# The count of further blocks is read before the last block, and the first products of both MLPs are split into a high and a low part

## The diff under test

Four things are changed.

1. POOL raises a new semaphore `s_asked` behind its two gathers of block 0, and DVE waits for it ahead of its first `make_low` of that stretch.
2. PE and DVE read `n_over` ahead of block 7. Their waits for block 7's results (`s_yev`; `s_yout`) go inside the `If`, and PE gets its own again ahead of the u products of the second MLP. DVE's wait for `s_low["sp"]` goes.
3. The two `stay_warm` matmuls over `b_bc` behind the jump go (each shows as two matmul records).
4. In `up(0)`, chunks 0 and 2 first do their six products with `xT_h` (`up_high`), ahead of the wait for `xT_l`, and the three with `xT_l` afterwards (`up_low`). The first chunk of the second MLP is split alike: six products behind `g_xh`, three behind `g_xl`.

```diff
             gather_x(0)
+            pool.sem_inc(s_asked, 1)
...
+            dve.wait_ge(s_asked, 1)
             make_low(dve, first[1])
             move_x(0)
...
             for e in range(E):
+                if e == E - 1:
+                    dve.wait_ge(s_meta, 1)
+                    last = dve.value_load(n_over[0:1, 0:1], min_val=0, max_val=NOV)
...
-            last = dve.value_load(n_over[0:1, 0:1], min_val=0, max_val=NOV)
-            dve.wait_ge(s_low["sp"], 3)
-            dve.wait_ge(s_yout[0], 16 * E)
-            dve.wait_ge(s_yout[1], 16 * E)
             w1_h, w1_l, w2_h, w2_l = slots[1]
             with dve.If(last >= 1):
+                for t in range(2):
+                    dve.wait_ge(s_yout[t], 16 * E)
...
+                early = (0, 2) if e == 0 else ()
+                if early:
+
+                    pe.wait_ge(s_low["w1"], 1)
+                    pe.wait_ge(s_xh, 2)
+                    for f in early:
+                        up_high(f, w1_h, w1_l)
                 pe.wait_ge(s_xl, 2 * e + 2)
...
-                    done = up_matmuls(f, w1_h, w1_l)
+                    done = up_low(f, w1_h) if f in early else up_matmuls(f, w1_h, w1_l)
...
             for e in range(E):
+                if e == E - 1:
+                    pe.wait_ge(s_meta, 1)
+                    last = pe.value_load(n_over[0:1, 0:1], min_val=0, max_val=NOV)
                 up(e)
...
-            pe.wait_ge(s_meta, 1)
-            last = pe.value_load(n_over[0:1, 0:1], min_val=0, max_val=NOV)
-            pe.wait_ge(s_yev, 2 * E)
             w1_h, w1_l, w2_h, w2_l = slots[1]
             with pe.If(last >= 1):
+                pe.wait_ge(s_yev, 2 * E)
...
-            stay_warm(2, b_bc[:, 0:512])
-
...
+                    if n == 0:
+
+                        pe.wait_ge(g_xh, 1)
+                        for k in range(KD):
+                            for w in (w_in_h, w_in_l):
+                                mm(bank[1][:, :], x2T_h[:, k, cols], w[:, k, FH:2 * FH], start=(k == 0 and w is w_in_h),
+                                   stop=False)
                     pe.wait_ge(g_xl, n + 1)
...
+                pe.wait_ge(s_yev, 2 * E)
                 for m0 in range(2 * KH):
```

More of the change, by code:

```diff
@@ L295, in build @@
         s_xin = [sem(f"s_xin{t}") for t in range(2)]
+        s_asked = sem("s_asked")
         s_xt = sem("s_xt")
@@ L1267, in up_matmuls, with up_high, up_low @@
                 return done
+            def up_high(f, w1_h, w1_l):
+                rows = slice(f * P, (f + 1) * P)
+                for k in range(KD):
+                    for w in (w1_h, w1_l):
+                        mm(bank[f // 2][:, (f % 2) * BLK:(f % 2 + 1) * BLK], w[:, k, rows], xT_h[:, k, :],
+                           start=(k == 0 and w is w1_h), stop=False)
+            def up_low(f, w1_h):
+                rows = slice(f * P, (f + 1) * P)
+                for k in range(KD):
+                    done = mm(bank[f // 2][:, (f % 2) * BLK:(f % 2 + 1) * BLK], w1_h[:, k, rows], xT_l[:, k, :],
+                              start=False, stop=(k == KD - 1))
+                return done
             def down_matmuls(k, t, w2_h, w2_l):
@@ L1357, in _ @@
                         transpose_x2(b, c + 1)
+                    cols = slice(c * P, (c + 1) * P)
+                    if n == 0:
+                        pe.wait_ge(g_xh, 1)
+                        for k in range(KD):
+                            for w in (w_in_h, w_in_l):
+                                mm(bank[1][:, :], x2T_h[:, k, cols], w[:, k, FH:2 * FH], start=(k == 0 and w is w_in_h),
+                                   stop=False)
                     pe.wait_ge(g_xl, n + 1)
@@ L1361, in _ @@
                     for k in range(KD):
-                        cols = slice(c * P, (c + 1) * P)
-                        done = three(bank[1 + c % 2][:, :], x2T_h[:, k, cols], x2T_l[:, k, cols],
-                                     w_in_h[:, k, FH:2 * FH], w_in_l[:, k, FH:2 * FH], k, KD - 1)
+                        if n == 0:
+                            done = mm(bank[1][:, :], x2T_l[:, k, cols], w_in_h[:, k, FH:2 * FH], start=False,
+                                      stop=(k == KD - 1))
+                        else:
+                            done = three(bank[1 + c % 2][:, :], x2T_h[:, k, cols], x2T_l[:, k, cols],
+                                         w_in_h[:, k, FH:2 * FH], w_in_l[:, k, FH:2 * FH], k, KD - 1)
                     done.then_inc(g_v, 1)
+                pe.wait_ge(s_yev, 2 * E)
                 for m0 in range(2 * KH):
```

## The program it belongs to

```python
# 1. linear attention with a decaying state, 8 heads of 48
y[t] = r[t] @ (state + u*k[t] v[t]); state = w * state + k[t] v[t]
# 2. mixture of 8 experts, one expert for each token
fresh_e = argmax(x @ w_gate)             # or the expert of the token before
h = maximum(x[b, s] @ w1[e], 0.0)        # w1[e]: 384 x 1024
out[b, s] = p[e] * (h @ w2[e])           # w2[e]: 1024 x 384
# 3. MLP with a spatial gate
h = maximum(x @ w_in, 0.0); u, v = h[..., :512], h[..., 512:]
v_n = (v - mean(v)) / sqrt(var(v) + 1e-6)
v_s = einsum('ts,bsd->btd', w_spatial, v_n) + b_spatial[None, :, None]
return (u * v_s) @ w_out
```

## The kernel as it stood

| | |
|---|---|
| median of 3 runs | 388.02 us (387.37 to 389.53) |
| the profiled execution's own time | 386.37 us |
| its span, first to last instruction | 384.6 us |
| PE busy | 362.9 us, 94% |
| DVE, ACT, POOL busy | 58%, 37%, 27% |
| DMA, mean over the span | 161 GB/s |
| longest waits of PE | 4.9 us (L1122, "issue"), 3.2 us (start), 2.5 us (gather of x), 2.0 us (first v), 1.6 us (xT_l), 0.9 us (x2T_l) |

### Its profile

How to read it: one execution, slowest core, us unless ns; L and a number is a source line. 1 busy time by engine, 2 the same in 40 slices (tenths; PEclk the granted TensorE clock), 3 DMA queues, 4 the chain that set the end, 5 groups by cost and what they waited for, 6 DMA issues and landing times.

```text
span 384.6 us, 6193 instructions
## 1 busy us (share of the span) xinstructions
PE 362.9 (94%) x2515; PEld 347.6 (90%) x2515; DVE 224.4 (58%) x379; ACT 141.6 (37%) x216; POOL 105.2 (27%) x121
## 2 busy tenths in 40 slices
PE   5799999998699999999999999499999999999995
PEld 5799899985699999999999999278999998999995
DVE  6799699637584948596574956058035506505530
ACT  1023233222273736456272435046411326621121
POOL 2697999603110203030110000515700002500000
PEclk9999999999899999999999999899999999999999
DMA  7979999810494867869594510400300020000012
GB/s 233 413 289 348 392 334 333 303 69 21 133 372 148 271 207 285 277 215 341 196 304 156 196 43 20 140 7 3 100 25 1 0 104 20 2 0 2 0 41 84
DMA packets 30800, 61.79 MB, mean 161 GB/s; under 512 B 2417, under 2 KB 17778, under 8 KB 30770
## 3 DMA queue, kind: packets, MB, share of 16 engines
q1 hardware_dynamic: 23762, 48.00, 35.8%
q10 hardware_dynamic: 5216, 7.87, 5.6%
q0 software_dynamic: 1792, 5.51, 4.6%
HBM read 51.33 MB, written 10.03 MB: 160 GB/s over the span
## 4 chain that ended last, share of the span: by engine, by line
PE 90%; DMA 3%; DVE 2%; issue 2%; SPq 1%; ACT 1%; POOL 0%; DVEq 0%; POOLq 0%
PE bank L1250 23%; PE bank L1252 23%; PE bank L1251 23%; PE bank L1176 6%; PE bank L1133 3%; PE bank L1172 2%; PE bank L1156 2%; DMA vN<-v_tok 2%; PE bank L1199 2%; PE bank L1146 1%; PE bank L1258 1%; PE bank L1189 1%; PE bank L1122 1%; DMA x_in<-x_dram,inv 1%; PE bank L1346 1%
## 5 line engine op out<-in xcount | busy, mean ns | idle before, releaser
L1250 PE MATMUL bank<-xT_h,w_h 128*128 128x256 f32 x192 | 55.1, 287 | 1.6 <-DVE xT_l L788 1.6
L396 DVE TENSOR_TENSOR w_l<-raw,w_h 128x1536 fp32r<-128x1536 f32 x29 | 50.4, 1756 | 9.8 <-ACT w_h L391 9.0
L1251 PE MATMUL bank<-xT_l,w_h 128*128 128x256 f32 x192 | 54.9, 286 | 0.0
L1252 PE MATMUL bank<-xT_h,w_l 128*128 128x256 f32 x192 | 54.8, 286 | 0.0
L391 ACT ACTIVATE w_h<-raw 128x1536 fp32r<-128x1536 f32 x32 | 46.8, 1484 | 12.1 <-DVE inv L768 7.7
L571 POOL DMA_INDIRECT x_in<-x_dram,inv x16 | 19.8, 1237 | 107.9 <-PE bank L1258 86.9
L1250 PE MATMUL bank<-w_h,hT_h 128*128 128x384 f32 x128 | 43.4, 339 | 0.0
L1252 PE MATMUL bank<-w_h,hT_l 128*128 128x384 f32 x128 | 42.8, 334 | 0.0
L1251 PE MATMUL bank<-w_l,hT_h 128*128 128x384 f32 x128 | 42.8, 334 | 0.0
L1031 ACT ACTIVATE hT_h<-bank 128x512 fp32r<-128x512 f32 x32 | 19.0, 594 | 59.9 <-PE bank L1252 59.9
L1250 PEld LDWEIGHTS bank<-xT_h,w_h 128*128 128x128 f32 x192 | 37.4, 195 | 1.9 <-DVE xT_l L788 1.9
(11 more groups left out here) (191 smaller groups left out, 809.4 us busy)
## 6 DMA issues: line engine op xcount, KB each, us to landing
raw<-w SPq DMA_DIRECT2D x28, 768.0 KB
vN<-v_tok SPq DMA_DIRECT2D x6, 576.0 KB, 6.6
rT<-r_feat SPq DMA_DIRECT2D x6, 512.0 KB, 7.3
kT<-k_feat SPq DMA_DIRECT2D x6, 512.0 KB, 8.4
kN<-k_tok SPq DMA_DIRECT2D x6, 512.0 KB, 8.6
raw<-w ACTq DMA_DIRECT2D x4, 768.0 KB
y_dram<-y_out SPq DMA_DIRECT2D x16, 192.0 KB, 1.9
rN<-r_tok SPq DMA_DIRECT2D x6, 384.0 KB, 7.2
```

The costliest lines, as they stand in the source:

```text
L396: eng.tensor_tensor(low, raw_of(n), high.bitcast(F32), ALU.subtract).then_inc(s_low[kind], 1)
L1250: mm(dst, left_h, right_h, start=(k == 0), stop=False)
L1251: mm(dst, left_h, right_l, start=False, stop=False)
L1252: return mm(dst, left_l, right_h, start=False, stop=(k == last_k))
```

## Expected

PE, busy 94% of 384.6 us, was taken as the bound, so time comes from its gaps or low clock. 0.67 + 0.3 + 0 + 3.55 = 4.5 us off gave 381.9 profiled, 383.5 us as median; range 380.3 to 385.3.

## Timing with the edit

The kernel now needs 1.4% less time.

The changed kernel has a median of 382.83 us (382.15 to 384.19), against 388.13 us for the kernel before in the same comparison: a ratio of 0.9861 [0.9815, 0.9907], so 5.3 us off. A second, larger comparison (`after_again`, 12 runs beside 29 of the kernel before) gave 384.36 us against 387.24, 0.9922 [0.9893, 0.9951], so 3.0 us off by the ratio. The intervals overlap; the effect lies at 1% or a little under. Medians are of all runs; the ratios leave out executions more than 1.5% above the fastest of their kernel.

The account below looks back on a forecast made before the run.

Parts of the forecast that it names:

- Part 1: Block 0's gathers: POOL's sequencer raises s_asked too early to hold DVE; gain taken as 0, bounds 0 and 1.11 us.
- DVE does stand back: Rival, block 0: DVE waits for both gathers, adding 1.11 us and some 0.4 by the clock; 382.0 us, chance 0.25.
- Part 2: Block 0: high products first let PE start behind ACT's second copy, at 99.53 instead of 100.20, gaining 0.67 us.
- The +0.3 for the clock: First gap, block 0: a shorter gap may avoid the half-rate stretch (+1.35) or put it on products (-0.35); 0.3 us taken.
- Part 3: Ahead of block 7: the early count load is done 0.48 us before the product is due; cost 0, otherwise 0.9.
- Part 4: Seam between the MLPs: branch runs beside the last products, first product at 247.0 instead of 252.0; net gain 3.55 us.
- the jump isn't run ahead: Rival, seam: the branch waits until PE's queue is empty, first product 0.8 us later; 384.3 us, chance 0.07.
- the 4.19 us aren't the jump's: Rival, seam: they are a PE start-up that would recur, so only the stay_warm work goes; 385.0 us, chance 0.03.
- The clock's price: Seam: after the idle time the half-rate stretch falls on products of the second MLP, costing 1.45 us.
- at most 1.70: Seam: upper bound in us on the clock's cost, half of one 3.41 us half-rate stretch.
- the instruction transfer comes about 4 us earlier, and without it the second gather takes 3.1 us: Seam: the second gather then lands at 245.8 instead of 247.3; 246.5 was taken, between the two.
- the last rival: The clock stays at 1.2 GHz through several stretches of the second MLP's first stage; up to 395 us, chance 0.08.

Follow-up runs that it names:

- after_again: The changed kernel, unedited, measured again with more rounds against the kernel before: 384.36 us, 0.9922.
- a1: The changed kernel without the semaphore s_asked, neither raised nor waited for: 384.52 us, 0.9927 to the kernel before.
- a2: The changed kernel with s_asked raised by a POOL memset behind the two gathers instead of a bare increment: 382.33 us, 0.9881 to the kernel before.
- b1: The kernel before with only the two stay_warm matmuls behind the jump taken away: 386.51 us, 0.9982.
- c2: The changed kernel with chunk 0 of the second MLP in the old order of products: 385.37 us, 0.9947 to the kernel before.
- b5: The kernel before with PE's s_yev wait moved inside the If, the count load unmoved and the dummy matmuls written to bank 0: 382.88 us, 0.99.
- b2: The kernel before with the count read ahead of block 7 and the waits in the jumped part, both stay_warm matmuls kept (bank 0): 383.52 us, 0.9911.
- d1: The changed kernel with the two stay_warm matmuls put back behind the jump, into bank 0: 382.86 us, 0.9884 to the kernel before.
- b4: The kernel before with only PE's count loaded ahead of block 7, the s_yev wait left in front of the branch: 387.85 us, 1.003.
- c1: The kernel before with only the split of chunks 0 and 2 of block 0 into early and late products: 387.07 us, 0.9986.

## Review

### Why the prediction was right, and where not

**Part 1, `s_asked`: right.** I took 0 because the earlier trace rows showed a bare increment that ran ahead. L580 and L396 show it, and `a1` agrees with it. The rival *DVE does stand back* did not happen as the change is written. Its mechanism is real in the second gather alone (`a2`): of its 1.11 us, 0.90 came in the asking, and the first product came 0.8 to 1.4 us sooner. The clock that I gave 0.4 us gave 2.0 against the two profiles of the changed kernel.

**Part 2, the early products: start right, clock mis-sized.** Of the 0.67 us 0.58 are there. The +0.3 for the clock was wrong in size and sign. I had bounded the half-rate stretch by the 3.41 us of the earlier trace rows; in both profiles of the changed kernel it was 6.8 us long, and the stretch up to the first `down` took 0.6 to 0.7 us more than before (11.25 and 11.35 for 10.63). The early products are not its cause: `b1`, which has none, had a stretch of 6.8 us at the same place and took 11.09, and `a1` and `c2`, which have them, had one of 3.4 us and took 10.56 and 10.77. What decides between 3.4 and 6.8 stays open; with the wait shortened by the memset there was none. The prediction also speaks of a gap of 4.9 us in the earlier trace rows; PE did two sets of transposes in that stretch, and its longest idle piece was 1.64 us.

**Part 3, the count ahead of block 7: right**, cost 0.

**Part 4, the jump: right in mechanism, sized too large.** The forecast was a branch near 238.8, 3.3 us ahead of the last product's end, and a first product 5.0 us behind it. Measured were 240.7 in an execution that ran 1.9 us later, which is again 3.3 us ahead, and 4.99 us. That 4.99 is the shortest seam of the five profiles with this jump and no dummy pair: the others are 5.56 (`c2`), 5.91 (`a1`), 6.17 (`after_again`) and 6.24 (`a2`), and the last three lie outside the bounds that I gave. In `after_again` the first gather, asked for at 243.00, landed only at 248.21. I had put the landing between 3.1 and 4.6 us; where the profiles record it for these two gathers, it was 3.1 to 5.2. So the agreement of the 4.99 with the forecast is in part luck. The rivals *the jump isn't run ahead* and *the 4.19 us aren't the jump's* fall: the branch starts 2.4 to 3.3 us ahead of the last product's end in `b5` and in the changed kernel, and PE's next matmuls in `b2` come 0.68 us behind it. Nor did the clock stay low through the v stage.

The clock's price was 1.45 us; the v stage took 1.72 more, and 0.8 to 2.5 more over those five profiles. Net of both, seam and v stage together went from 23.96 to 20.74, 3.2 us against the forecast's 3.55; in the other four it was 1.6 to 3.0. The bound "at most 1.70" was wrong in its reason: it held one stretch of 3.41 us to be all that a gap can bring, and 6.8 us came.

The step "the instruction transfer comes about 4 us earlier, and without it the second gather takes 3.1 us" was wrong as well. In the changed kernel the transfer starts at 242.3, before both asks. But the second gather, asked for at 244.57, still kept PE waiting until 248.39, 3.8 us. And a second transfer on q8, which the prediction did not know of, starts at 245.59, beside this gather:

```profile
q8 instruction: 1, 0.02, 5.4%
```

(The window is 245.5 to 246.8 us.) The kernel before has two as well, at 243.99 and 247.71. Whether a transfer slows a gather stays open: the slow first gather of `after_again` met none in its first 3.1 us.

**What I missed** is what the removed `stay_warm` could have done. I priced it as 3.49 us of cost against a clock of at most 1.70. That holds while the jump is late. With the jump early the same two matmuls lie in the wait for the gathers and cost nothing, while they keep the clock up in four profiles of five: `b2` shows it in its v stage, 14.00 against 15.75, and `d1` is the one where they did not. The rule of the Trainium skill that I cited ("TensorE: Matmul & The Clock Gate", Part 1: activity lifts the clock out of its throttled default) was the better guide than I let it be; the traces agree in the main, at 378.3 us with the waits filled and the memset. The other rule of the Trainium skill, 108 ns for a compare-and-branch ("Advanced Engine Details and Errata", Control Flow Timing), fits DVE's branch (72 ns) and no jump of PE over this body, 3.6 to 4.2 us in every profile.

**The total.** The first comparison's 5.3 us and the second's 3.0 lie on both sides of the forecast's 4.5. The second has more runs (12 against 4), and the stretches of the two profiles give 2.8 and 2.1 us, so the gain was forecast too large, and that the first comparison came so near is in part luck. The terms that came out smaller are the clock in the first gap (-0.6 to -0.7 for +0.3), the clock's price at the seam, and the seam itself where a gather lands late. Two slips change nothing: 54 products at 0.23 us are 12.4 us and not 12.6, and the last rival, given 0.08, is split into 0.05 and 0.04.

### What to carry to other kernels

A jump over a long body cost PE's sequencer 4 us here, and they were hidden only where the sequencer might run ahead of its queue (`b5` against `b4`): put no semaphore wait between the last queued work and the branch, and move it inside or behind. A bare increment marked the place of the sequencer, not of the engine (raised at 94.2 us, with the gathers worked through until 97.3); to order other engines' work behind an engine's, let one of its instructions carry it. Where TensorE has to wait for data anyway, a few dummy matmuls inside the wait were free, and here they and the memset together took off more than the change itself (0.9922 to 0.9784); in front of work that was ready they bought clock at about what they cost (`b1`).

### What the runs showed of the hardware that was not expected

- Half-rate stretches came at 3.4 us and at 6.8 us (one of 10.2 in `c1`). How many of them an execution has differs between runs of one kernel, and with them its time: in the kernel before 385.5 us at a mean clock of 0.991 and 388.7 at 0.978.
- PE's branch over the body took 4.19, 4.03, 3.71 and 3.81 us in four kernels, with matmuls still queued (the second and the last) or none (the first and the third). DVE's took 0.07.
- The first gather of block 0 took 1.17 to 1.18 us to ask for in every kernel (those of the seam 0.95), with or without `w_l` beside it; the second 1.82 to 1.86 beside `w_l` and 0.96 without. Why the first is slow stays open.
